# Gate and value as seven block products in six passes of 768 tokens, with weights reloaded and split in each pass

**Profiler page.** One profiled execution on the slowest core, in us unless ns is written; L12 is line 12 of the kernel. 1 busy time (PEld: TensorE's weight loads), 2 busy tenths in 40 slices (PEclk: granted clock), 3 DMA queues, 4 the chain that ended last, 5 costly groups with the idle time before them and its releaser, 6 DMA issues.

```text
span 1053.0 us, 14289 instructions
## 1 busy us (share of the span) xinstructions
PE 1030.1 (98%) x5766; PEld 898.0 (85%) x5766; DVE 347.1 (33%) x636; ACT 311.2 (30%) x856; POOL 128.9 (12%) x79
## 2 busy tenths in 40 slices
PE   7999979999999999999999999999999999999998
PEld 5777768888888888899999988888888888999998
DVE  4888852112111311131221332232224222323222
ACT  4778873232111211121233421121112111212111
POOL 4233244330000000000015520000000000000000
PEclk6999999999999999999999999999999999999999
DMA  4344533211100200020043330010002000200000
GB/s 186 118 159 139 174 137 142 95 56 43 37 1 1 70 0 0 0 70 1 1 159 120 120 100 1 1 51 30 1 1 70 0 0 0 70 1 1 32 1 31
DMA packets 21163, 58.35 MB, mean 55 GB/s; under 512 B 1536, under 2 KB 5632, under 8 KB 21120
## 3 DMA queue, kind: packets, MB, share of 16 engines
q1 hardware_dynamic: 21120, 57.75, 16.1%
HBM read 43.59 MB, written 14.16 MB: 55 GB/s over the span
## 4 chain that ended last, share of the span: by engine, by line
PE 92%; ACT 5%; POOL 1%; DVE 1%; issue 1%; DMA 0%; ACTq 0%; SPq 0%; DVEq 0%
PE ps L822 19%; PE ps L823 19%; PE ps L824 19%; PE ps L841 9%; PE ps L842 9%; PE ps L843 9%; ACT p_loc L342 4%; PE ps L747 2%; PE ps L671 2%; PE ps L735 1%; PE ps L665 1%; ACT pt_pool L379 1%; POOL x_lo L326 1%; PE ps L714 0%; DMA consts<-in_constants 0%
## 5 line engine op out<-in xcount | busy, mean ns | idle before, releaser
L822 PE MATMUL ps<-x_hi,w_slot 128*128 128x512 f32 (+1 forms) x952 | 350.1, 368 | 1.8 <-DVE x_lo L582 1.8
L824 PE MATMUL ps<-x_hi,w_slot 128*128 128x512 f32 (+1 forms) x952 | 350.0, 368 | 0.0
L823 PE MATMUL ps<-x_lo,w_slot 128*128 128x512 f32 (+1 forms) x952 | 349.8, 367 | 0.0
L627 DVE TENSOR_TENSOR prod<-ps,sig 128x512 f32<-128x512 f32 (+1 forms) x120 | 76.6, 638 | 380.3 <-PE ps L824 365.7
L822 PEld LDWEIGHTS ps<-x_hi,w_slot 128*128 128x128 f32 x952 | 179.1, 188 | 24.8 <-DVE x_lo L582 2.2
L824 PEld LDWEIGHTS ps<-x_hi,w_slot 128*128 128x128 f32 x952 | 179.0, 188 | 22.4
L823 PEld LDWEIGHTS ps<-x_lo,w_slot 128*128 128x128 f32 x952 | 179.1, 188 | 22.0
L841 PE MATMUL ps<-h_hi,w_slot 128*128 128x512 f32 (+1 forms) x480 | 176.4, 368 | 0.0
L843 PE MATMUL ps<-h_hi,w_slot 128*128 128x512 f32 (+1 forms) x480 | 176.2, 367 | 0.0
L842 PE MATMUL ps<-h_lo,w_slot 128*128 128x512 f32 (+1 forms) x480 | 176.2, 367 | 0.0
L430 ACT ACTIVATE sig<-ps 128x512 f32<-128x512 f32 (+1 forms) x120 | 66.7, 555 | 360.9 <-PE ps L824 357.8
(11 more groups left out here) (76 smaller groups left out, 603.7 us busy)
## 6 DMA issues: line engine op xcount, KB each, us to landing
w_raw<-in_weights SPq DMA_DIRECT2D x24, 768.0 KB, 4.3
qk_in<-in_qk_t SPq DMA_DIRECT2D x16, 576.0 KB, 4.3
x_raw<-activations SPq DMA_DIRECT2D x6, 1024.0 KB, 7.0
vw_in<-in_v_win SPq DMA_DIRECT2D x16, 320.0 KB, 3.2
activations<-x_out SPq DMA_DIRECT2D x16, 288.0 KB, 2.1
activations<-y_out SPq DMA_DIRECT2D x3, 1024.0 KB, 5.1
x_raw<-activations SPq DMA_DIRECT2D x4, 768.0 KB, 6.7
out<-y_out SPq DMA_DIRECT2D x3, 1024.0 KB, 5.1
```

The lines of the kernel that those rows point to most:

```text
L627: nc.vector.tensor_tensor(prod[:, f % 2, 0:n], value, sig[:, 0:n], ALU.mult).then_inc(prod_done, 1)
L822: nc.tensor.matmul(ps[:, bank, 0:n], w[:, 0, :], x_hi[:, c, 0:n], start=(c == 0), stop=False)
L823: nc.tensor.matmul(ps[:, bank, 0:n], w[:, 0, :], x_lo[:, c, 0:n], start=False, stop=False)
L824: last = nc.tensor.matmul(ps[:, bank, 0:n], w[:, 1, :], x_hi[:, c, 0:n], start=False, stop=(c == DC - 1))
```

**Timings so far.**

- median of 3 executions: 1054.57 us
- profiled execution, its own time: 1054.82 us
- its span in the profile: 1053.0 us
- TensorE matmul busy: 1030.1 us, 98% of the span, 5766 matmuls
- TensorE weight load busy: 898.0 us, 85%
- VectorE busy: 347.1 us, 33%
- ScalarE busy: 311.2 us, 30%
- GpSimd busy: 128.9 us, 12%
- chain that ended last: TensorE 92%, ScalarE 5%, GpSimd 1%, VectorE 1%
- granted TensorE clock, mean: 0.987 of full speed

**Computes.**

```python
def _moe_ref(x, w_gate, w_val, w_out):
    gate = 1.0 / (1.0 + np.exp(-(x @ w_gate)))
    val = x @ w_val
    return (gate * val @ w_out).astype(np.float32)

def _moe2_ref(x, w_gate, w_val, w_out):
    g = x @ w_gate
    silu = g * (1.0 / (1.0 + np.exp(-g)))
    val = x @ w_val
    return (silu * val @ w_out).astype(np.float32)

def reference(**kwargs):
    attn_out = _attn_ref(q, k, v)      # local attention plus pooled attention
    x = attn_out.transpose(0, 2, 1, 3).reshape(2304, 512)
    x = _moe_ref(x, ...)
    return _moe2_ref(x, ...)
```

**Modification.** The gate and value weights of a hidden block, with the 512 inputs cut in two halves, form a 2 by 2 block matrix; the inputs of a pass of 768 tokens, cut in two halves of 384, form the other. Their product is made of seven block products (Strassen's identity in the form of Winograd) instead of eight. All matmuls are 384 wide. Sums of weights (`sum_s`) and of inputs (`sums_t`) are made on GpSimd, and each sum is split into high and low parts like the rest. The seven results are put together by VectorE in `u2`, `u4`, `u3`, `gate` and `value`. There are three passes a layer. The weights are loaded and split again for each hidden block of each pass, two blocks ahead of their use at most. The output product adds pairs of hidden blocks in PSUM; six of the eight output pieces go through two rotating banks and are added up in SBUF by VectorE (`add_y`), two stay in PSUM for the pass. Inputs of the next pass are split during the pass before; those of the first pass during attention. The diff, cut to its core:

```diff
-WIDTHS = (512, 512, 512, 384, 384)
-STARTS = (0, 512, 1024, 1536, 1920)
-TN = max(WIDTHS)
-TG = len(WIDTHS)
-GV_BANKS = ((0, 1), (2, 3))
-Y_BANK = 4
...
+A11, A12, A22, S3, S2, S4, S1 = range(7)
+B11, B21, B22, T1, T3, T4, T2 = range(7)
+MATS = 7
+P1, P6, P5, P2, P3, P7, P4 = range(7)
+FACTORS = ((A11, B11), (S2, T2), (S1, T1), (A12, B21), (S4, B22), (S3, T3), (A22, T4))
+PLACE_A21, PLACE_A11, PLACE_A12, PLACE_A22 = range(4)
+B_ORDER = (B11, B21, B22, T1, T3, T2, T4)
...
+            def split_a(F):
+                raw, mat = a_raw[:, F % 2], a_mat[:, F % 2]
+                pool.wait_ge(a_hi, F + 1)
+                nc.gpsimd.tensor_tensor(mat[:, 1, 0:3].rearrange("p a c n -> p (a c n)"),
+                                        raw[:, 1:4].rearrange("p a c n -> p (a c n)"),
+                                        mat[:, 0, 0:3].rearrange("p a c n -> p (a c n)").bitcast(F32),
+                                        ALU.subtract).then_inc(a_lo, 1)
...
+            def sum_s(F):
+                raw = a_raw[:, F % 2].rearrange("p a c n -> p a (c n)")
+                pool.wait_ge(a_lo, F + 1)
+                nc.gpsimd.tensor_tensor(raw[:, PLACE_A22], raw[:, PLACE_A21], raw[:, PLACE_A22], ALU.add).then_inc(s_sum, 1)
+                pool.wait_ge(s_sum, 4 * F + 1)
+                nc.gpsimd.tensor_tensor(raw[:, PLACE_A21], raw[:, PLACE_A11], raw[:, PLACE_A21], ALU.subtract).then_inc(s_sum, 1)
+                pool.wait_ge(s_sum, 4 * F + 2)
+                nc.gpsimd.tensor_tensor(raw[:, PLACE_A11], raw[:, PLACE_A22], raw[:, PLACE_A11], ALU.subtract).then_inc(s_sum, 1)
+                pool.wait_ge(s_sum, 4 * F + 3)
+                nc.gpsimd.tensor_tensor(raw[:, PLACE_A12], raw[:, PLACE_A12], raw[:, PLACE_A11], ALU.subtract).then_inc(s_sum, 1)
...
+            def split_s(F):
+                raw, mat = a_raw[:, F % 2], a_mat[:, F % 2]
+                pool.wait_ge(s_hi, F + 1)
+                nc.gpsimd.tensor_tensor(mat[:, 1, 3:MATS].rearrange("p a c n -> p (a c n)"),
+                                        raw.rearrange("p a c n -> p (a c n)"),
+                                        mat[:, 0, 3:MATS].rearrange("p a c n -> p (a c n)").bitcast(F32),
+                                        ALU.subtract).then_inc(s_lo, 1)
...
+            def sums_t(p):
+                pool.wait_ge(b_lo, MATS * p + 3)
+                x11, x12, x21, x22 = (x_raw[:, k, :, HALF * t:HALF * (t + 1)] for k in range(2) for t in range(2))
+                nc.gpsimd.tensor_tensor(x11, x12, x11, ALU.subtract).then_inc(t_sum, 1)
+                pool.wait_ge(t_sum, 4 * p + 1)
+                nc.gpsimd.tensor_tensor(x12, x22, x12, ALU.subtract).then_inc(t_sum, 1)
+                pool.wait_ge(t_sum, 4 * p + 2)
+                nc.gpsimd.tensor_tensor(x22, x22, x11, ALU.subtract).then_inc(t_sum, 1)
+                pool.wait_ge(t_sum, 4 * p + 3)
+                nc.gpsimd.tensor_tensor(x21, x21, x22, ALU.subtract).then_inc(t_sum, 1)
...
+            for F in range(LAYERS * PASSES * FB):
+                p, f = F // FB, F % FB
+                last = F == LAYERS * PASSES * FB - 1
+                if not last:
+                    split_a(F + 1)
+                    sum_s(F + 1)
+                split_o(F)
+                if f == SUMS_AT and p < LAST_PASS:
+                    sums_t(p + 1)
+                if not last:
+                    split_s(F + 1)
...
+            def block_f(F):
+                p, f = F // FB, F % FB
+                last = F == LAYERS * PASSES * FB - 1
+                keep_p1(F)
+                if F == 0:
+                    take_rest(UNITS - 1)
                 if not last:
...
+            def split_h(F):
+                dve.wait_ge(h_hi_done, F + 1)
+                nc.vector.tensor_tensor(h_mat[:, F % RING, 1], value[:], h_mat[:, F % RING, 0].bitcast(F32),
+                                        ALU.subtract).then_inc(h_lo_done, 1)
...
+            def block_f(F, between=None):
+                p, f, silu = F // FB, F % FB, F >= FB * PASSES
+                if F > 0:
+                    split_h(F - 1)
+                dve.wait_ge(mat_done[P6], F + 1)
+                dve.wait_ge(p1_kept, F + 1)
+                if F > 0:
+                    dve.wait_ge(u3_done, F)
+                nc.vector.tensor_tensor(u2[:], mat(F, P6), p1[:], ALU.add).then_inc(u2_done, 1)
+                if F == 0:
+                    take_v(UNITS - 1, 1)
+                dve.wait_ge(p5_kept, F + 1)
+                dve.wait_ge(u2_done, F + 1)
+                if F > 0:
+                    dve.wait_ge(gate_done, 2 * F)
+                nc.vector.tensor_tensor(u4[:], p5[:], u2[:], ALU.add).then_inc(u4_done, 1)
+                if F == 0:
+                    copy_pooled(UNITS - 1)
+                    combine(UNITS - 1, UNITS // 2 - 1, 1)
+                add_y(F, 0)
+                dve.wait_ge(mat_done[P2], F + 1)
+                if F > 0:
+                    dve.wait_ge(silu_done if silu and F > FB * PASSES else sig_done,
+                                F - FB * PASSES if silu and F > FB * PASSES else F)
+                nc.vector.tensor_tensor(gate[:, 0:HALF], mat(F, P2), p1[:], ALU.add).then_inc(gate_done, 1)
+                dve.wait_ge(mat_done[P3], F + 1)
+                dve.wait_ge(u4_done, F + 1)
+                nc.vector.tensor_tensor(gate[:, HALF:PAIR], mat(F, P3), u4[:], ALU.add).then_inc(gate_done, 1)
+                add_y(F, 1)
+                if f in HI_AT and p < LAST_PASS:
+                    split_b(p + 1, HI_AT[f])
+                dve.wait_ge(mat_done[P7], F + 1)
+                if F > 0:
+                    dve.wait_ge(value_done, 2 * F)
+                nc.vector.tensor_tensor(u3[:], mat(F, P7), u2[:], ALU.add).then_inc(u3_done, 1)
+                dve.wait_ge(u3_done, F + 1)
+                dve.wait_ge(p5_kept, F + 1)
+                if F > 0:
+                    dve.wait_ge(h_lo_done, F)
+                nc.vector.tensor_tensor(value[:, HALF:PAIR], u3[:], p5[:], ALU.add).then_inc(value_done, 1)
+                dve.wait_ge(sig_done, F + 1)
+                if silu:
+                    nc.vector.tensor_tensor(sig[:], gate[:], sig[:], ALU.mult).then_inc(silu_done, 1)
+                    dve.wait_ge(silu_done, F - FB * PASSES + 1)
+                add_y(F, 2)
+                dve.wait_ge(mat_done[P4], F + 1)
+                nc.vector.tensor_tensor(value[:, 0:HALF], mat(F, P4), u3[:], ALU.add).then_inc(value_done, 1)
+                dve.wait_ge(value_done, 2 * F + 2)
+                nc.vector.tensor_tensor(value[:], value[:], sig[:], ALU.mult).then_inc(prod_done, 1)
...
+            def product(F, f, i, bx):
+                a, b = FACTORS[i]
+                bank = (MATS * f + i) % MAT_BANKS
+                if i == P1:
+                    pe.wait_ge(a_lo, F + 1)
+                if i == P6:
+                    pe.wait_ge(s_lo, F + 1)
+                if not isinstance(F, int) or F > 0:
+                    if i == P1:
+                        pe.wait_ge(gate_done, 2 * F - 1)
+                    if i == P6:
+                        pe.wait_ge(gate_done, 2 * F)
+                    if i == P5:
+                        pe.wait_ge(u3_done, F)
+                    if i == P2:
+                        pe.wait_ge(value_done, 2 * F)
+                if i == P3:
+                    pe.wait_ge(p1_kept, F + 1)
+                if i == P7:
+                    pe.wait_ge(u2_done, F + 1)
+                if i == P4:
+                    pe.wait_ge(p5_kept, F + 1)
+                dst = ps[:, bank, 0:HALF]
+                for c in range(2):
+                    w, x = a_mat[:, f % 2, :, a, c, :], b_mat[bx][:, :, b, c, :]
+                    nc.tensor.matmul(dst, w[:, 0, :], x[:, 0, :], start=(c == 0), stop=False)
+                    nc.tensor.matmul(dst, w[:, 0, :], x[:, 1, :], start=False, stop=False)
+                    last = nc.tensor.matmul(dst, w[:, 1, :], x[:, 0, :], start=False, stop=(c == 1))
+                last.then_inc(mat_done[i], 1)
+            def project(p, f, slot):
+                F = FB * p + f
+                k, group = 4 * (f % 2) + slot, (f // 2 - 1) % (FB // 2)
+                if slot == 0 and f % 2 == 0:
+                    pe.wait_ge(h_lo_done, F)
+                    pe.wait_ge(o_lo, F)
+                if k in KEPT:
...
                         pe.wait_ge(pt_ready, 4 * UNITS)
-                    elif f == 0:
-                        pe.wait_ge(y_copied_act, g)
-                        pe.wait_ge(y_copied_dve, g)
-                    for c in range(DC):
-                        w, dst = w_slot[f][:, :, 2, c, :], ps[:, Y_BANK + c, 0:n]
-                        nc.tensor.matmul(dst, w[:, 0, :], h_hi[:, f % 2, 0:n], start=(f == 0), stop=False)
-                        nc.tensor.matmul(dst, w[:, 0, :], h_lo[:, f % 2, 0:n], start=False, stop=False)
-                        last = nc.tensor.matmul(dst, w[:, 1, :], h_hi[:, f % 2, 0:n], start=False,
```

(155 more changed lines are left out.)

450 lines of the change are left out of this document (213 added, 237 removed).

**Predicted.** GpSimd and VectorE's two-SBUF operations, adding up, were expected to hold the kernel: 936 us for blocks at 13 us each, 30 for input sums, 168 for attention, start and tail, 1134; eased to 1120 us, range 1030 to 1190.

**Outcome.** The edit cost 15.9% of the run time.

The changed kernel takes 1222.27 us (median of 4 executions, 1217.91 to 1225.32) against 1054.35 us. The ratio is 1.159, with a 95% interval of 1.1555 to 1.1626. The profiled execution took 1222.4 us, its span is 1220.6 us.

A forecast was written before the change was run, and what follows sets the result against it.

The forecast's parts named there:

- Its mechanism: In the feed-forward blocks: a VectorE operation with two SBUF inputs waits for GpSimd's operation to end, so their times add up.
- the lower clock after TensorE's waits: In the feed-forward layers: the forecast had no term for it and counted every matmul at 173 ns.
- the time outside the layers' blocks: Attention, start and tail: 168 us, what the old kernel leaves beside its layers' matmuls, kept unchanged.
- TensorE's own time: Both feed-forward layers: 72 blocks of 66 narrow matmuls, 4752 at 173 ns, 822 us.
- 13 us a block: Each of 72 hidden blocks: 13 us, 936 us in all, as chains nearly fill a block of 11.4 us before waiting.
- 30 us for the input sums: GpSimd's sums_t, put into one block of a pass with 7 us more work: 30 us in all.
- the streams that the forecast added up: GpSimd plus VectorE's two-SBUF operations: about 139 and 149 us a pass against TensorE's 137, 864 us with perfect packing.
- the forecast's own sum, 1134: Whole kernel: 936 us for the blocks, 30 for sums_t and 168 for attention, start and tail.
- a little milder: Whole kernel: the last step, from the sum of 1134 us to 1120 us as likeliest.
- packing losses: In the blocks: GpSimd and VectorE would not pack perfectly to 864 us, so 13 us a block was taken.
- The strongest way to a faster kernel: In the layers: waits fall into slack, only sums_t stalls TensorE, 4 us in five passes, about 1010 us; faster had 0.2.

**Why the prediction was right in its direction and cause and wrong in its size.**

The prediction was 1120 us with a range of 1030 to 1190; the kernel took 1222 us. Its mechanism, GpSimd and VectorE excluding each other, is what the runs show. What failed are two terms of its sum: the lower clock after TensorE's waits was put at nothing and cost some 50 us, and the time outside the layers' blocks was put at 168 us and took 207.

**The main cause, foreseen.** In the changed kernel GpSimd splits and sums weights in every block, and four of VectorE's operations in a block have two SBUF inputs (five with the inputs' low parts, six with layer 2's SiLU). The two kinds exclude each other. A 384-wide addition takes 1449 ns with two SBUF inputs and 553 ns with one in PSUM, in the same stretch, and each of the 71 that were measured ended 0.41 to 0.46 us after the GpSimd operation in which it began. With GpSimd's work replaced, after the first four blocks, by memsets of equal length, which read nothing (the low parts are then a constant), the kernel took 1084.6 us: exclusion costs 1222 - 1085 = 138 us. The Trainium skill says this in "SBUF — State Buffer", section "SBUF: two separate sides": the pair of ports is an exclusive lock, held for the whole instruction, between a GpSimd operation and a VectorE operation with two SBUF inputs, the latter only against a GpSimd operation that reads SBUF. The traces agree on both points: 1449 ns beside subtractions, 558 ns beside memsets.

**TensorE's own time, right.** 4752 matmuls of 384 columns at 173 ns were forecast, 822 us. With GpSimd's operations cut to 16 columns they came every 174 ns, 828 us.

**The waits inside the blocks, near, and partly by luck.** The forecast was 13 us a block instead of 11.4 and 30 us for the input sums, together 936 + 30 - 822 = 144 us. From the first product on TensorE waited 122.3 us for the split of the weight sums and 11.3 us for the low part of the hidden values, 134 us. Some 35 of them fall in the five blocks with input sums (6.7 to 8.0 each), the rest in the others. But the 13 us were read off no row, and the streams that the forecast added up were too short. It had 7.6 us of GpSimd in a block and 7 for the input sums; the trace has 8.3 undisturbed (2.33 + 1.81 + 1.28 + 4 x 0.73) and 8.7. (Its own parts also make 134 and 145 us a pass, not 139 and 149, and 1.75 us over 3 x 512 is 1.14 ns an element, not 1.09.) With VectorE's undisturbed 3.0 us, 0.95 for each low part of the inputs and 0.95 for a SiLU, the two streams need 152 us in a pass of layer 1 and 163 in one of layer 2, by this estimate some 930 us in all instead of 864. The 72 blocks took 1013 us, 14.1 each.

**The clock, a step left out.** The sum counted a wait at its own length. The changed kernel's trace shows that a wait goes on costing after it ends. These are four windows around one wait of 6.7 us that ends at 432.4 us:

```profile
core 0: us, PE busy (x) PEld busy (x) DVE busy (x) ACT busy (x) POOL busy (x), PEclk, DMA share, GB/s
424.00:432.40 8.40, 1.75 (x11) 1.43 (x9) 3.98 (x4) 1.95 (x3) 8.24 (x5) 0.83 0.00 0
432.40:435.80 3.40, 3.33 (x10) 3.33 (x11) 0.56 (x1) 0.00 (x0) 3.24 (x4) 0.50 0.46 158
435.80:439.00 3.20, 3.20 (x18) 3.20 (x18) 1.40 (x3) 1.01 (x2) 2.75 (x4) 0.91 0.00 1
439.00:442.00 3.00, 3.00 (x19) 3.00 (x18) 0.99 (x3) 1.62 (x2) 0.02 (x1) 1.00 0.34 87
```

After the wait the granted clock was 0.50, the lower level of 1.2 GHz, with ten matmuls in 3.4 us; then it went back to 1.00. From the first product to the end of the last block TensorE was busy for 882 us, where its 4704 feed-forward matmuls there take 820 us at 174 ns. A few of the 62 us are attention's last matmuls. In the same stretch 283 matmuls began 0.32 us after the one before instead of 0.17, 41 us in all; with those right behind a wait or at a change of the clock it is 53 us. So the lower clock cost some 50 us, by this estimate. Short waits cost less, but the length of a wait doesn't settle it: after one of 1.8 us that ended at 308.9 us the clock was 0.60 from 309.4 to 313.0, after another of 1.8 us that ended at 574.5 it was 1.00 from 574.8 to 578.4. In the version that took 1063.9 us (two additions from PSUM, input sums spread, queue order, earlier high split), one wait from 240 to 1000 us was of 2.8 us and the others of at most 1.5, and the clock there was 1.00.

**The start, a term mis-sized.** The sum kept 168 us for attention, start and tail, as the kernel before has. But the change also puts the splits of the first pass's inputs into attention, and GpSimd's pooled sums stood behind them in its queue. TensorE waited 31.3 us for those sums. Its first feed-forward product began at 189.6 us instead of 147.2, and attention's last matmul ended at 198.4 instead of 164.1. With the pooled sums put ahead in the queue, nothing else changed, the kernel took 1193.3 us, 29 us less. Start and tail take 207 us in all (189.6 before the first product, 17.5 after the last).

So the forecast's own sum, 1134, with 39 us more outside the blocks, some 50 for the clock and 10 less of waits, comes to 1213, near the measured 1222. The prediction went below that sum, to 1120, "a little milder", and no row gave a reason for it. The range ended at 1190 because it held only packing losses.

**The other side.** The strongest way to a faster kernel was that the waits fall into slack, with a stall from the input sums alone, at 1010 us. Without exclusion that is nearly what is seen: the kernel with equal memsets, after its first blocks, waited in the layers once in each of the five passes with input sums, 6.2 us each time and not 4, and besides that for 1.1 us. But it took 1085 us, for the late start, 10.6 us of waits in the first blocks and some 14 us of lower clock come on top.

**What the seven products are worth.** With GpSimd's layer operations cut to 16 columns and its pooled sums put ahead in the queue the kernel took 1017.8 us, 36 us under the kernel before, where TensorE's matmuls alone save 63. The rest goes to an attention that ends 5.5 us later (its last matmul at 169.6 us against 164.1), to 11.5 us of waits, most of them in the first blocks, and to some 9 us of lower clock. So the 168 us of loss are 36 saved, 29 for the queue's order, 39 for GpSimd's undisturbed length and 138 for exclusion (each with its share of the clock): -36 + 29 + 39 + 138 = 170. The terms follow from one order of taking causes away. They don't all add: an earlier start of the weights' split gave 43 us in the changed kernel as it is, and 66 us once two of VectorE's additions read PSUM, the input sums were spread and the pooled sums stood ahead in the queue. Alone, spreading the input sums was not run; on top of the other two it gave about 4 us, if those add, against 20 to 30 expected.

**What to carry to other kernels.**

Before work is moved to an idle GpSimd, count VectorE's operations with two SBUF inputs: their time and GpSimd's add up, and the blocked time shows as VectorE busy, not idle. Taking one operand from PSUM in two of them, where it comes from a matmul anyway, gave 59 us here without removing an operation of VectorE; it also saved ScalarE a copy that VectorE had waited for, and the two were not told apart. Look also at what stands at the head of an in-order queue and at how long TensorE's waits are: starting a chain 3 us earlier was worth 43 to 66 us, and part of that is the clock, which stayed up where the waits were nearly all of 1.5 us or less. Split weights that don't fit in SBUF can be written out once and read back: that made 1058.2 us of 1130.4, and with the earlier split 1036.3, 1.8% under the kernel before.

**What the runs showed of the hardware that was not expected.**

- GpSimd's memset of float32 runs beside VectorE's two-SBUF operations without slowing them (558 ns for 384 columns, where an addition with a PSUM input took 553), and takes 955 ns for 1024 columns and 312 for 256; a subtraction of 1024 takes 2.33 us.
- A wait of 6.7 us left TensorE at the lower clock for about 4 us afterwards. Of two waits of 1.8 us in the same kernel one was followed by a granted clock of 0.60 over 3.6 us and the other by 1.00. A kernel whose waits were of at most 1.5 us, but for one of 2.8, showed the upper level from 240 to 1000 us.
- A VectorE operation with two SBUF inputs that begins while a GpSimd subtraction or addition runs ends a fixed time after it (0.41 to 0.47 us at 384 columns, in all 140 cases of two of them), and its recorded duration covers the blocked time.
- Reading 2.3 MB of split weights in each block of two passes in three, with the DMA engines busy 67% of the time from 240 to 1000 us, didn't slow TensorE's matmuls: in the kernel of 1036 us they took 174.5 ns each there (4269 in 745.2 busy us), and the waits were for other engines.
